# Routing logits as eight more columns of the dense layer's second product

## The diff under test

The gate's product with the dense layer's second weights, `w_out @ w_gate`, is made once, at the end of the prologue: a copy of `w_out` turned on the host and the gate padded to 32 columns are loaded, twelve products give the 8 x 2048 result in four quarters of 32 partitions, and four transposes bring it to the layout of `w_out`. It is split into high and low parts and becomes columns 384 to 391 of `w_out`. Each `down` product then has 392 columns, and the logits are copied from the accumulators to `lg`. `turn2` and `logits` are gone; `choice` and `place` of a group stand after step 5 of the next one. In the tail `choice` comes first, with one part of the expert weights' split between it and `place`.

```diff
-    return out + [("flag",), ("pre", 0)]
+    return out + [("flag",), ("pre", 0), ("gate_weights",)]
...
-        if 0 < g < NG - 1 and i in (5, 9, 13):
-            out.append(("logits", (g - 1) * TG + (i - 5) // 4))
-        elif 0 < g < NG - 1 and i == 14:
-            out.append(("choice", g - 1))
-        elif 0 < g < NG - 1 and i == 15:
-            out.append(("place", g - 1))
+        if 0 < g < NG and i == PLACE:
+            out += [("choice", g - 1), ("place", g - 1, min((g + 1) * TG + PLACE // 4, NT))]
...
-    out = [("hi", 0, 4), ("hi", 0, 5)]
-    out += [("turn2", T + j, NT, g) for j in range(TG)]
-    out += [("lo", 0, 4), ("lo", 0, 5)]
-    out += [("logits", T + j) for j in range(TG)] + [("choice", g), ("place", g)]
+    out = [("choice", g), ("hi", 0, 4), ("hi", 0, 5), ("lo", 0, 4), ("place", g, NT)]
     out += [("scatter", T + j) for j in range(TG)]
-    out += [("split", 0, 6), ("split", 0, 7), ("count",)]
+    out += [("count",), ("lo", 0, 5), ("split", 0, 6), ("split", 0, 7)]
...
             load_qkv(0)
+            sp.dma_start(w_gate_s[:], w_gate.rearrange("(c p) n -> p c n", p=P)).then_inc(s_wg, 16)
+            sp.dma_start(w_turned[:], w_out_t.rearrange("(c p) f -> p c f", p=P)).then_inc(s_wt, 16)
             load_qkv(1)
...
+                        if g < NG - 1:
+                            act.wait_ge(s_xa[0], g + 1)
+                            act.wait_ge(s_xa[2], g + 1)
+                            if g:
+                                act.wait_ge(s_dv, 6 * g - 3)
+                            nc.scalar.copy(lg[:], acc[:, :, DM:WO]).then_inc(s_lg, 1)
+                    elif item[0] == "gate_weights":
+                        act.wait_ge(s_wog, 1)
+                        nc.scalar.copy(wog[:], b0).then_inc(s_wogs, 1)
+                        act.wait_ge(s_wogt, 1)
+                        nc.scalar.activation(over_gate(w_out_s[0]), wog_turned, ACT.Copy).then_inc(s_wogh, 1)
...
+            def gate_weights():
+                dve.wait_ge(s_wogh, 1)
+                vec.tensor_tensor(over_gate(w_out_s[1]), wog_turned, over_gate(w_out_s[0]).bitcast(FP32), ALU.subtract
+                                  ).then_inc(s_wogl, 1)
...
                     if f == 0 and n:
                         pe.wait_ge(s_xa[j], g)
+                        pe.wait_ge(s_lg, g)
                     for a, b in parts:
-                        last = mm(acc_bank[j][:, 0:DM], gT[a][:, n % GR, j * P:(j + 1) * P], w[b][:, f],
+                        last = mm(acc_bank[j][:, 0:WO], gT[a][:, n % GR, j * P:(j + 1) * P], w[b][:, f],
...
+                    elif item[0] == "gate_weights":
+                        pe.wait_ge(s_wg, 16)
+                        pe.wait_ge(s_wt, 16)
                         for c in range(KC):
-                            last = nc.tensor.transpose(x2_bank(T)[:, c * P:(c + 1) * P],
-                                                       xa[:, T % (2 * TG), c * P:(c + 1) * P], ident)
-                        last.then_inc(s_x2t, 1)
...
+                            for q in range(QUARTERS):
+                                last = mm(b0[q * EP:(q + 1) * EP, :], w_gate_s[:, c], w_turned[:, c, q * 512:(q + 1) * 512],
+                                          start=(c == 0), stop=(c == KC - 1))
+                        last.then_inc(s_wog, 1)
+                        pe.wait_ge(s_wogs, 1)
+                        pe.wait_ge(s_m1, 1)
+                        for j in range(NF1 // QUARTERS):
+                            last = nc.tensor.transpose(b1[:, j * P:(j + 1) * P], wog[:, j * P:(j + 1) * P], ident)
+                        last.then_inc(s_wogt, 1)
                     elif item[0] == "place":
                         g = item[1]
+                        pe.wait_ge(s_st, updates(item[2]))
                         pe.wait_ge(s_oh, (TG + 1) * g + TG - 1)
```

More of the change, by code:

```diff
@@ L28 @@
 KC = DM // P
+QUARTERS = 4
 NLW = DM + 16
+EP = 32
 QKK = 2 * PAIRS * P + DM
@@ L35 @@
 E = 8
+WO = DM + E
 F2 = 1024
@@ L50 @@
 INITS, ZEROS = 4, 2
+PLACE = 5
 def gate_of(T):
@@ L112, in body_schedule @@
     for T in range(TG):
-        out += [("scores", T), ("pre", T + 1), ("grow", T + 1), ("state", T, 0, 0), ("y", T)]
+        out += [("scores", T), ("pre", T + 1), ("grow", T + 1), ("state", T, 0), ("y", T)]
         out += [split_in.pop(0) for _ in range(2)]
@@ L119, in body_schedule @@
     out.append(("w_out", 0))
-    turns = places = 0
-    routing, scatters = [], []
+    places, routing = 0, []
     for n in range(NG * NF1 + LAG):
@@ L131, in body_schedule @@
             elif part == 2:
-                out += [("state", T, turns, places), ("y", T)]
+                out += [("state", T, places), ("y", T)]
             elif part == 3:
                 out.append(("x", T))
-                if g:
-                    out.append(("turn2", turns, T + 1, places))
-                    turns += 1
         last = n >= LAG and (n - LAG) % NF1 == NF1 - 1
@@ L146, in body_schedule @@
             out.append(("w_out", i // 2 + 1))
-        if routing:
-            out.append(routing.pop(0))
         if last:
             out.append(("x2_act", (n - LAG) // NF1))
-        if 0 < g < NG - 1 and i in (5, 9, 13):
-            out.append(("logits", (g - 1) * TG + (i - 5) // 4))
-        elif 0 < g < NG - 1 and i == 14:
-            out.append(("choice", g - 1))
-        elif 0 < g < NG - 1 and i == 15:
-            out.append(("place", g - 1))
-            places += 1
[L158 to L166, removed]
+        if 0 < g < NG and i == PLACE:
+            out += [("choice", g - 1), ("place", g - 1, min((g + 1) * TG + PLACE // 4, NT))]
+            places += 1
+            routing = [("scatter", (g - 1) * TG + j) for j in range(TG)]
+        elif routing:
+            out.append(routing.pop(0))
         if g == NG - 1 and i in (5, 7, 9, 11):
             out.append(("split", 0, (i - 5) // 2))
-    assert not routing and not scatters
+    assert not routing
     return out
@@ L175, in tail_schedule, with build @@
     g, T = NG - 1, (NG - 1) * TG
-    out = [("hi", 0, 4), ("hi", 0, 5)]
-    out += [("turn2", T + j, NT, g) for j in range(TG)]
-    out += [("lo", 0, 4), ("lo", 0, 5)]
-    out += [("logits", T + j) for j in range(TG)] + [("choice", g), ("place", g)]
+    out = [("choice", g), ("hi", 0, 4), ("hi", 0, 5), ("lo", 0, 4), ("place", g, NT)]
     out += [("scatter", T + j) for j in range(TG)]
-    out += [("split", 0, 6), ("split", 0, 7), ("count",)]
+    out += [("count",), ("lo", 0, 5), ("split", 0, 6), ("split", 0, 7)]
     out.append(("experts",))
     return out
-def build(nc, f_in, qkk_in, v_in, w_in, w_out, w_gate, w1, w2, consts, out):
+def build(nc, f_in, qkk_in, v_in, w_in, w_out, w_out_t, w_gate, w1, w2, consts, out):
     ctx = ExitStack()
@@ L212, in c_ @@
             return cst[:, at + lo:at + (n if hi is None else hi)]
-        w_gate_s = sb("w_gate_s", [P, KC, E])
+        w_gate_s = sb("w_gate_s", [P, KC, EP])
+        lg = sb("lg", [P, TG, E])
         tmx = sb("tmx", [P, 1])
@@ L231, in build @@
         assert xa_at[0] <= room[0]
-        far_at = [room[0]]
-        x2T = sb("x2T", [P, 2, KC, P])
-        far = sb("far", [P, ROW], at=far_at)
+        far = sb("far", [P, ROW])
         yo = xa
@@ L243, in build @@
         out_at = [room[0]]
-        w_out_s = [sb(f"w_out_{part}", [P, NF1 * DM], FP32R) for part in ("hi", "lo")]
+        w_out_s = [sb(f"w_out_{part}", [P, NF1, WO], FP32R) for part in ("hi", "lo")]
         m_at = [room[0]]
@@ L252, in build @@
         w_in_raw = sb("w_in_raw", [P, KC * F1], at=[out_at[0] - 4 * KC * F1])
-        w_out_raw = sb("w_out_raw", [P, NF1 * DM], at=[m_at[0] - 4 * NF1 * DM])
+        w_out_raw = sb("w_out_raw", [P, NF1, WO], at=[m_at[0] - 4 * NF1 * WO])
+        assert F1 <= NF1 * WO // KC
+        turned_at = [out_at[0]]
+        w_turned = sb("w_turned", [P, KC, F1], at=turned_at)
+        assert turned_at[0] <= m_at[0] - 4 * NF1 * WO
+        wog = sb("wog", [P, P * QUARTERS], at=[m_at[0]])
         g_raw = sb("g_raw", [P, GR, GN], at=[a_at[0] - 4 * GR * GN])
@@ L283, in build @@
         assert e_a[0] <= end
-        NCH = KC * F1 // SPLITS
-        assert KC * F1 == NF1 * DM and NCH % DM == 0
         CH = WN // 4
-        b0, b1, b2, b3, b4, b5 = (bank(f"bank{i}") for i in range(6))
+        acc = ctx.enter_context(nc.psum_tensor("acc", [P, TG, 512], FP32))
+        b0, b1, b2 = (acc[:, j] for j in range(TG))
+        b3, b4, b5 = (bank(f"bank{i}") for i in range(3, 6))
         bA = ctx.enter_context(nc.psum_tensor("bankA", [P, 2, 512], FP32))
@@ L307, in pre_bank @@
             return (b3[:], b4[:]) if T <= TG else (A0, A1)
-        def x2_bank(T):
-            g, j = divmod(T, TG)
-            return [A1, A0, b4[:]][j] if g == NG - 1 else (A1 if g == NG - 2 else b5[:])
         acc_bank = [b0, b1, b2]
-        lgb = b5[:, DM:DM + TG * E].rearrange("p (t e) -> p t e", t=TG)
         psb = b5[:, DM + 32:DM + 32 + TG * E].rearrange("p (t e) -> p t e", t=TG)
```

(68 more changed lines are left out.)

## The computation

```python
def _moe_ref(x, w_in, w_out):
    h = x @ w_in
    sp = np.where(h > 20.0, h, np.log1p(np.exp(np.minimum(h, 20.0))))
    g = h * np.tanh(sp)
    return (g @ w_out).astype(np.float32)

def _moe2_ref(x, w_gate, w1, w2, capacity):
    logits = x @ w_gate                       # 384 -> 8
    expert_idx = np.argmax(logits, axis=1)
    logits_s = logits - logits.max(-1, keepdims=True)
    probs = np.exp(logits_s)
    probs /= probs.sum(-1, keepdims=True) + 1e-09
    gate_w = probs[np.arange(N), expert_idx]
    ...
    # token i takes slot counts[e] of its expert e, up to capacity
    h = np.maximum(np.einsum('ecd,edf->ecf', disp, w1), 0.0)
    y = np.einsum('ecf,efd->ecd', h, w2)
    # out[i] = gate_w[i] * y[expert_idx[i], pos[i]]
```

## Baseline

| what | value |
|---|---|
| median of 3 runs | 527.41 us (527.13 to 531.74) |
| the profiled execution, its own time | 530.02 us |
| its span | 528.1 us |
| TensorE busy | 473.1 us (90%) |
| VectorE busy | 329.5 us (62%) |
| ScalarE busy | 254.9 us (48%) |
| GpSimd busy | 121.2 us (23%) |
| chain that ended last | PE 79%, DMA 7%, DVE 6%, issue 3%, ACT 3% |
| mean granted TensorE clock | 0.934 |

### Its profile

The page is one execution under the profiler, slowest core; times in us unless marked ns, Lnnn a source line. Parts: engine busy times, 40 slices in busy tenths (PEclk is TensorE's granted clock), DMA queues, the critical chain, the costliest instruction groups (busy, mean ns, idle before and its releaser), DMA issues.

```text
span 528.1 us, 8955 instructions
## 1 busy us (share of the span) xinstructions
PE 473.1 (90%) x3435; PEld 449.9 (85%) x3435; DVE 329.5 (62%) x656; ACT 254.9 (48%) x506; POOL 121.2 (23%) x109
## 2 busy tenths in 40 slices
PE   2868778999999999999999999993699999999994
PEld 2756668899989999899999899882599999999993
DVE  4435556766676465867445876864387678677830
ACT  5322354665656355545536566652156345633520
POOL 0000012222422122332213533442011220222022
PEclk9975678999999899999989999996699999999998
DMA  8728255352010211030006100001836756585300
GB/s 307 279 62 307 70 195 191 95 215 71 2 55 16 71 37 34 1 117 1 1 1 226 45 16 1 17 30 45 329 119 211 288 186 242 187 296 181 129 29 27
DMA packets 31093, 62.46 MB, mean 118 GB/s; under 512 B 2612, under 2 KB 23628, under 8 KB 31040
## 3 DMA queue, kind: packets, MB, share of 16 engines
q1 hardware_dynamic: 28736, 57.03, 31.3%
q0 software_dynamic: 2304, 4.74, 2.4%
HBM read 49.92 MB, written 14.19 MB: 121 GB/s over the span
## 4 chain that ended last, share of the span: by engine, by line
PE 79%; DMA 7%; DVE 6%; issue 3%; ACT 3%; POOL 0%; POOLq 0%; SPq 0%; DVEq 0%
PE bank L1182 18%; PE bank L1199 17%; PE bank L1244 13%; DMA xs<-dispatched 5%; PE bankA L1152 5%; PE bank L1231 4%; PE bankA L1231 4%; PE bankA L1099 3%; PE bankA L1149 2%; PE bankA L1082 2%; PE bank L1063 1%; PE bank L1082 1%; PE bank L1328 1%; PE bankA L1084 1%; PE bankA L1182 1%
## 5 line engine op out<-in xcount | busy, mean ns | idle before, releaser
L476 POOL TENSOR_SCALAR mu<-mu 128x384 f32<-128x384 f32 x64 | 77.4, 1209 | 256.7 <-ACT mu L572 256.6
L831 DVE TENSOR_TENSOR g_raw<-mh,ml 128x384 f32<-128x384 f32 x64 | 35.8, 560 | 84.3 <-ACT ml L580 84.0
L1182 PE MATMUL bank<-xT_hi,w_in_hi 128*128 128x384 f32 x177 | 66.9, 378 | 2.8 <-DVE xT_lo L810 2.6
L918 DVE TENSOR_TENSOR w_lo<-stage,w_hi 128x768 fp32r<-128x768 f32 x64 | 59.8, 954 | 9.1 <-ACT w_hi L589 9.1
L1199 PE MATMUL bank<-w_out_hi,g_hi 128*128 128x384 f32 x192 | 65.0, 338 | 0.5 <-DVE g_lo L844 0.5
L1199 PE MATMUL bank<-w_out_lo,g_hi 128*128 128x384 f32 x192 | 64.7, 337 | 0.0
L1199 PE MATMUL bank<-w_out_hi,g_lo 128*128 128x384 f32 x192 | 64.6, 337 | 0.0
L1182 PE MATMUL bank<-xT_hi,w_in_lo 128*128 128x384 f32 x177 | 61.5, 348 | 0.0
L1182 PE MATMUL bank<-xT_lo,w_in_hi 128*128 128x384 f32 x177 | 61.4, 347 | 0.0
L495 POOL DMA_INDIRECT out<-xa,tok x24 | 28.7, 1196 | 127.8 <-DVE xa L949 111.5
L572 ACT ACTIVATE mu<-bank 128x384 f32<-128x384 f32 x59 | 29.0, 491 | 54.7 <-PE bank L1182 50.5
(11 more groups left out here) (139 smaller groups left out, 1077.1 us busy)
## 6 DMA issues: line engine op xcount, KB each, us to landing
stage<-in_moe_w SPq DMA_DIRECT2D x16, 1536.0 KB, 7.1
qkk<-in_qk SPq DMA_DIRECT2D x12, 704.0 KB, 4.1
dispatched<-far SPq DMA_DIRECT2D x4, 1158.0 KB, 7.4
xs<-dispatched SPq DMA_DIRECT2D x8, 579.0 KB, 7.5
w_in_raw<-in_moe_w_in SPq DMA_DIRECT2D x4, 768.0 KB, 13.1
w_out_raw<-in_moe_w_out SPq DMA_DIRECT2D x2, 1536.0 KB, 8.4
vt<-in_v SPq DMA_DIRECT2D x12, 192.0 KB, 2.4
out<-far SPq DMA_DIRECT2D x2, 1152.0 KB, 6.2
```

The source lines that it names most:

```text
L476: nc.gpsimd.tensor_scalar(mu[:, n % 2], mu[:, n % 2], E20, None, ALU.min).then_inc(s_um, 1)
L831: vec.tensor_tensor(g_raw[:, (n - 1) % GR], mh[:, (n - 1) % 2], ml[:, (n - 1) % 2], ALU.mult).then_inc(s_g, 1)
L918: vec.tensor_tensor(lo[:, part], stage[m][:, part], hi[:, part].bitcast(FP32), ALU.subtract).then_inc(s_lo, 1)
L1182: last = mm(mlp_bank(n)[:, 0:GN], w[a][:, c, f * P:(f + 1) * P], xT[g % 2][b][:, c], start=(c == 0 and a == b), stop=(c == KC - 1 and a == 1))
```

## On the chip

The kernel now needs 1.4% more time.

| | before | after |
|---|---|---|
| median of four runs | 529.01 us | 537.13 us |
| ratio, 95% interval | | 1.0144 [1.0106, 1.0183] |
| the profiled execution, its own time | 530.02 us | 535.35 us |
| its span | 528.1 us | 533.5 us |

Slower by 1.4%. The page of after first; its first lines are span, busy time of each engine, and of the costliest groups those of the `down` product, now 392 columns wide.

The account below looks back on a forecast made before the run. The tensor engine bounds about 75 to 355 us, chains of cross-engine waits the start and between the networks. Start +12, body -9 +2 +8, tail -3 sum to +10 us, less a little for clock: 536 us, range 525 to 544.

Parts of the forecast that it names:

- The wait of the placement: Body, choice and placement in one step: tensor engine waits 3 to 4 us in each of three groups, against about 1; +8 us.
- Turns and logits out: Body: nine turns and nine logit sets leave the tensor engine, about 1.0 us a pair; -9 us.
- eight more columns: Body: eight more columns on 576 products cost about 2 us.
- The start: Before the attention loop: 24 gate passes without overlap, estimated 11.5 us, plus copy, transposes and splits; first scores about 12 us later.
- The tail: From the last down product to the choice, the chain shrinks to about 1 us; -3 us.
- The sum: Whole kernel: +12 - 9 + 2 + 8 - 3 = +10 us, less a little for a better clock; 536 us.
- better clock after the busier start: After the start: a better clock takes a little off the +10 us sum; no size given.
- The way to a faster kernel: Quarters run side by side, placement's wait stays 1 us: about 521 us; chance of faster by over 1% 0.10.

## Review

### Why the kernel became slower, and where the prediction stood

**The main cause.** The change put the placement into the same step as the choice that it needs. TensorE takes its work in order, so it stood idle until VectorE, which is a step behind, had chosen: 3.67, 3.63 and 3.64 us in the three groups of the body, against 0.81, 0.81 and 1.18 us before, 8.1 us more on an engine that is the limit there. With the placement moved three steps behind the choice, and nothing else of the change undone, those waits were gone and the time went from 1.0144 to 0.9939 of that before [0.9911, 0.9967]. The other way round, the kernel before with only its choice and placement merged took 1.03 times as long [1.0241, 1.0359]. So the idea of the change is worth a gain of 0.6%, and its order of work turned it into a loss of 1.4%.

Point by point:

- **The wait of the placement, forecast at +8 us:** right, +8.1 us in the traces, and by the mechanism that was forecast. It was read from the timeline before: the up product's end, VectorE's last part of that step 3.6 us later, 1.7 us of choice, and only 1.6 us of other TensorE work.
- **The clock after the waits:** the forecast put nothing for it. After the first wait, which ended at 176.47 us, the granted clock was 0.50 from 178 to 180 us and at 1.00 again from 182 us on. Compared with the run whose placement came three steps later, without these waits, the body took 12.9 us longer for 10.9 us of waits.
- **Turns and logits out, forecast at -9 us; eight more columns, at +2 us:** fit. Consecutive down products stand 178.0 ns apart, 173.4 ns before, so 576 of them cost 2.6 us. In the run without waits the body was 7.8 us shorter than before, which after 2.6 us for the columns and 2.8 us for the old waits leaves about 7.6 us for the turns and logits, together with small waits that came and went.
- **The start, forecast at +12 us:** the term that was mis-sized; the twelve gate products, 24 passes, took 3.84 us, not 11.5. The estimate took the 1.91 us of sixteen passes with 64 stationary columns as a row of sixteen, 0.93 ns a column, and concluded "so I expect no overlap between the four quarters either". That reading failed: in the trace these passes start in pairs, one of each column half, 7 ns apart, and the next pair follows after 0.21 us. The halves did run side by side, and so did the four quarters of the gate's product: four passes start within 20 ns, and at the end of the product the next four follow 0.43 us later, the time that one pass takes alone. With the quarters made one after the other the 24 passes took 5.37 us, since up to three quarters still overlapped.
- **What the start cost in the end:** the first scores were 5.4 us late, the first up product only 2.4 us, at a granted clock of 0.74 against 0.61 from 30 to 60 us. That 0.61 belongs to the one profile of before, not to its code: the kernel before with only choice and placement merged has the same start, had 0.77 there, and came to its first up product at 66.83 us in place of 70.25. Against that profile the change is 5.5 us late at the first scores and 5.8 us at the first up product, so the start costs between 2.4 and 5.8 us by the profile compared with, and nearer to the upper end at a like clock. The forecast's "better clock after the busier start" is not shown: 0.77 without the gate's product, 0.74 with it.
- **The tail, forecast at -3 us:** right up to the slots and then given back. From the end of the last down product to the slots the chain shrank from 7.9 to 4.8 us. But three subtractions of VectorE now ran beside the first scatter, which took 2.99 us in place of 1.05; the stretch gained 1.1 us only. With VectorE held until the scatters were done, the scatter took 1.06 us and the stretch was 1.9 us shorter.
- **The sum, forecast at 536 us:** measured 537.13. That it is so near is partly luck: the start was taken at least 6 us too dear, while the clock after the waits (about 2 us) and the slow scatter (1.9 us) were left out and turns and logits gave 7.6 us, not 9. The two medians (529.01 and 537.13) lie 8.1 us apart, the two profiled spans 5.4 us; the start of the profile of before, 3.4 us later at its first up product than the other profile of the same code, can account for that.
- **The way to a faster kernel, given at 521 us:** its conditions were that the four quarters run side by side and that the placement still waits 1 us. The first came true, the second did not. In the run with the placement three steps later both held, and the kernel took 524.55 us, 3.2 us less than the one before in place of the 6 us that were forecast.

The Trainium skill says in "TensorEngine Tiling (Array Packing)", Key Properties, that different tiles of the array can execute in parallel. The trace agrees: four passes of the four column quarters start within 20 ns, and four together take the 0.43 us that one takes alone.

The Trainium skill says in "SBUF — State Buffer", Who interferes with whom, that a VectorE instruction with two operands in SBUF contends with a GpSimd instruction that reads SBUF. The trace agrees for the scatter of after: 2.99 us beside three such subtractions, 1.06 us without them.

What stays open: the first three rounds of the gate's product started 0.85 us apart and the last three 0.43 us, at a granted clock that the profile gives as 1.00 for both; nothing on record tells why. Before the change two such subtractions ran next to the first scatter of the tail too, and it took 1.05 us all the same; no run tells what made the difference. Which part of the lower clock in the body belongs to which wait was not separated either, since some stretches at the lower level are also there in the kernel before.

### What to carry to other kernels

When work is taken off a saturated engine, look at what order the remaining work is left in: a consumer in the same step as its producer on a slower engine costs the saturated engine the lag of the other (here about 3.6 us each time). Put several steps between the two, and check whether what follows the consumer (here a state update that shares its PSUM bank) waits for the same result, because a wait that is moved by one step may only change its name. Before the time of a group of products is divided by their number, look at when each of them starts: products that start in pairs already run side by side, and the time of one is that from pair to pair.

### What the hardware showed that was not expected

Float32 passes of 512 columns with 32 stationary columns ran four at a time, one in each column quarter, in the 0.43 us that one takes alone. An order of work that finishes one quarter before the next did not stop this: the next quarter's first pass started 0.89 us after that of the quarter ahead, beside its third of six and so ahead of three passes that stand before it in the kernel's text, and the 24 passes took 5.37 us where a row of them would take an estimated 10.3 us. Per column and pass, 32 and 64 stationary columns cost the same (0.84 and 0.85 ns at the faster pace). And the first wait of 3.67 us was followed by a granted clock of 0.50 for at least 2 us, so it cost more than its own length.
